# Border between two feed-forward layers: operand sums formed one stage earlier, two result quarters kept in PSUM, sixteen weight roundings moved to VectorE

## What was changed

- The four operand sums of the border keep their arithmetic, but y22 and y11 are no longer copied out: the result stays in the PSUM banks of products p7 and p2 (c22, c11), and the sums and splits read them there, one 128 x 448 tile at a time. y22 and y11 in SBUF now receive the sums.
- At the border each sum is issued before the split of the operand ahead of it. The weight sums of p5 and p6 of block 0 are issued two items before the end of layer 1, those of p3 and p7 between the splits.
- The order of the weight rows in the ring changes: the two rows of block 0 are loaded before the last two rows of layer 1's second matrix, and p5's eight rows are interleaved with p1's places.
- The weight sums and the first sums of activations of layer 1's second matrix are issued during its first matrix, and the fourth differences eight items earlier.
- The rounding of weight units 3 to 18 (`HI_ON_DVE`) is done on VectorE after the unit's activation, not on ScalarE.
- p4 of layer 1 and the first products of layer 2 wait for the readers of the kept banks.

```diff
@@ -106,31 +106,43 @@
     return "second1", ORDER[(n - GEMM2[1]) // PQ], (n - GEMM2[1]) % PQ
 
 
+def raw_rows(n):
+
+    stage, p, j = item_name(n)
+    if stage == "first":
+        return [n % MAT_UNITS]
+    if stage == "blocks":
+        rows = [LAYER_UNITS + j, LAYER_UNITS + j + HF]
+        return {"p5": rows[1:], "p7": rows, "p4": rows[1:]}.get(p, rows[:1])
+    return [LAYER_UNITS * (stage == "second1") + MAT_UNITS + q * PQ + j for q in QUARTERS[p]]
+
+
 def raw_tables():
 
-    rows, reads, last = [], [], {}
-    for n in range(ITEMS):
+
+    order = list(range(FIRST_UNITS - PQ))
+    for j in range(PQ):
+        order += [FIRST_UNITS - PQ + j, FIRST_UNITS + PQ + j]
+    order += [n for n in range(FIRST_UNITS, GEMM1 - 2) if not FIRST_UNITS + PQ <= n < FIRST_UNITS + 2 * PQ]
+    order += [GEMM1, GEMM1 - 2, GEMM1 - 1] + list(range(GEMM1 + 1, ITEMS))
+    rows, reads, last = [], {}, {}
+    for n in order:
         stage, p, j = item_name(n)
-        if stage == "first":
-            rows.append(n % MAT_UNITS)
-            reads.append([len(rows) - 1])
-        elif stage == "blocks":
-            if p == "p1":
-                rows += [LAYER_UNITS + j, LAYER_UNITS + j + HF]
-                r0 = len(rows) - 2
-            reads.append({"p5": [r0 + 1], "p7": [r0, r0 + 1], "p4": [r0 + 1]}.get(p, [r0]))
-        else:
-            base = LAYER_UNITS * (stage == "second1") + MAT_UNITS
-            reads.append([])
-            for q in QUARTERS[p]:
-                rows.append(base + q * PQ + j)
-                reads[-1].append(len(rows) - 1)
-        for r in reads[-1]:
-            last[r] = n
-    return rows, reads, last
+        if stage != "blocks":
+            reads[n] = list(range(len(rows), len(rows) + len(raw_rows(n))))
+            rows += raw_rows(n)
+        elif p == "p1":
+            both = [len(rows), len(rows) + 1]
+            rows += raw_rows(n + ORDER.index("p7"))
+            for k, one in enumerate(ORDER):
+                reads[n + k] = {"p5": both[1:], "p7": both, "p4": both[1:]}.get(one, both[:1])
+        for r in reads[n]:
+            last[r] = max(n, last.get(r, 0))
+    return rows, [reads[n] for n in range(ITEMS)], last
 
 
 RAW_ROWS, ITEM_RAWS, LAST_READER = raw_tables()
+HI_ON_DVE = [u + AHEAD for u in range(MAT_UNITS)]
 LO_ON_DVE = [n for l in range(2) for n in range(GEMM2[l] + PRE, GEMM2[l] + FULL2)]
 LO_ON_POOL = [n for n in range(ITEMS) if n not in LO_ON_DVE]
 SUM_ITEMS = [n for n in range(ITEMS) if item_name(n)[1] in SUMS]
...
@@ -251,6 +262,22 @@
         banks_of = [{p: [bank(order[i]) for i in places] for p, places in (
             ("p1", (0, 1, 2)), ("p5", (3, 4, 5)), ("p6", (6, 7, 0)), ("p3", (1, 2, 6)), ("p7", (3, 4, 5)),
             ("p2", (7, 0, 1)), ("p4", (2, 6, 3)))} for order in ((0, 1, 2, 3, 4, 5, 6, 7), (4, 5, 7, 0, 1, 2, 6, 3))]
+
+        c22, c11 = banks_of[0]["p7"], banks_of[0]["p2"]
+
+        def tiles(a):
+            return a if isinstance(a, list) else [a[:, t, :] for t in range(HC)]
+
+        def x_tiles(p):
+
+            if p in ("p3", "p1"):
+                return list(zip(x_parts_tiles(p, 0), x_parts_tiles(p, 1), {"p3": c22, "p1": c11}[p]))
+            return [(x_parts_of[p][0][:, :, :], x_parts_of[p][1][:, :, :],
+                     {"p7": y22, "p5": y12, "p6": y11, "p2": y21, "p4": y21}[p][:, :, :])]
+
+        def x_parts_tiles(p, i):
+            return tiles(x_parts_of[p][i])
+
         block_ring = (4, 5, 7, 0, 1, 2, 6, 3)
 
         def block_bank(i, p):
...
@@ -324,6 +352,12 @@
                 return (n - GEMM1) % (2 * RING) // 2, (n - GEMM1) % 2 * HC
             return (n if n < GEMM1 else n - GEMM2[1]) % RING, 0
 
+        def high_done(n):
+
+            if n in HI_ON_DVE:
+                return w_hi_dve, HI_ON_DVE.index(n) + 1
+            return w_hi_done, n + 1 - sum(m < n for m in HI_ON_DVE)
+
         def split_done(n):
 
             if n in LO_ON_DVE:
@@ -372,6 +406,10 @@
             if l and p in quarter:
                 there = quarter_done, 4 * (c - 1) + quarter[p]
             return rows_of[:, 2 * j:2 * j + 2, :], there
+
+        def xc_count(p):
+
+            return sum(HC if one in ("p3", "p1") else 1 for one in X_GROUPS[:X_GROUPS.index(p) + 1])
 
         def quarter_no(i, p):
             return 4 * i + ("p3", "p7", "p2", "p4").index(p) + 1
...
@@ -604,17 +642,20 @@
                     nc.scalar.activation(kept_p1[l][:, t, :], banks_of[l]["p1"][t], ACT.Copy).then_inc(p1_kept, 1)
 
             def x_high(p):
-                if p in ("p3", "p1", "p2"):
-                    act.wait_ge({"p3": y22_done, "p1": y11_done, "p2": y21_done}[p], HC)
-                else:
-                    act.wait_ge(x_sum_done, ("p7", "p5", "p6", "p4").index(p) + 1)
-                nc.scalar.activation(x_parts_of[p][0][:, :, :], x_source[p][:, :, :], ACT.Copy).then_inc(xc_hi_done, 1)
+                if p == "p2":
+                    act.wait_ge(y21_done, HC)
+                elif p not in ("p3", "p1"):
+                    act.wait_ge(x_sum_done, HC * (("p7", "p5", "p6", "p4").index(p) + 1))
+                for t, (hi, _, rows_of) in enumerate(x_tiles(p)):
+                    if p in ("p3", "p1"):
+                        act.wait_ge(y22_done if p == "p3" else y11_done, t + 1)
+                    nc.scalar.activation(hi, rows_of, ACT.Copy).then_inc(xc_hi_done, 1)
 
             def block_keep(i):
                 act.wait_ge(unit_done, product_no(i, "p1"))
                 if i == 0:
 
-                    act.wait_ge(xc_split, X_GROUPS.index("p5") + 1)
+                    act.wait_ge(xc_split, xc_count("p5"))
                 else:
                     act.wait_ge(h_done, quarter_no(i - 1, "p2"))
                 nc.scalar.activation(block_p1, block_bank(i, "p1"), ACT.Copy).then_inc(block_p1_kept, 1)
@@ -632,7 +673,8 @@
                     if n == 2 * PQ - 1:
                         keep(l)
                     w_high(GEMM2[l] + n)
-                    g_high(l, n)
+                    if l or n > PRE:
+                        g_high(l, n)
                     if l == 0 and n == 24:
                         x_high("p3")
                     if l == 0 and n == 26:
@@ -640,7 +682,8 @@
 
             def unit(u):
                 hidden(u)
-                w_high(u + AHEAD)
+                if u + AHEAD not in HI_ON_DVE:
+                    w_high(u + AHEAD)
 
             act.wait_ge(zero_set, 1)
             nc.scalar.activation(table_load[:, :], zero[:, :], ACT.Tanh).then_inc(table_loaded, 1)
@@ -659,12 +702,12 @@
                     w_high((s - 11) // 2)
             for u in range(units_ending_at(STEPS - 1)[0], FIRST_UNITS):
                 unit(u)
-                if u - MAT_UNITS in (6, 8, 10):
+                if u - MAT_UNITS in (6, 8, 10, 12):
                     g_high(0, (u - MAT_UNITS - 6) // 2)
             second(0)
+            x_high("p1")
             w_high(GEMM1)
             w_high(GEMM1 + 1)
-            x_high("p1")
             w_high(GEMM1 + 2)
             w_high(GEMM1 + 3)
             x_high("p5")
@@ -734,6 +777,12 @@
                 dve.wait_ge(act_done, u + 1)
                 nc.vector.scalar_tensor_tensor(out=unit_hidden(u), in0=act_g[:, u % 2, :], scalar=1.0, in1=unit_bank(u),
                                                op0=ALU.subtract, op1=ALU.max).then_inc(g_done, 1)
+
+            def w_high(n):
+                dve.wait_ge(*loaded(ITEM_RAWS[n][0]))
+                if place_user(n) is not None:
+                    dve.wait_ge(*done(place_user(n)))
+                nc.vector.tensor_copy(w_part(w_hi, n), w_source(n)).then_inc(w_hi_dve, 1)
 
             def first_difference(l, c):
                 if l == 0:
...
@@ -814,18 +863,23 @@
 
                 dve.wait_ge(pair_done, product_end(l, p))
                 for t in range(HC):
-                    nc.vector.tensor_tensor(dst[:, t, :], kept[:, t, :], banks_of[l][p][t], ALU.add).then_inc(there, 1)
+                    ps = banks_of[l][p][t]
+                    nc.vector.tensor_tensor(ps if dst is None else dst[:, t, :], kept[:, t, :], ps, ALU.add).then_inc(there, 1)
 
             def x_low(p):
-                dve.wait_ge(xc_hi_done, X_GROUPS.index(p) + 1)
-                nc.vector.tensor_tensor(x_parts_of[p][1][:, :, :], x_source[p][:, :, :], f32(x_parts_of[p][0][:, :, :]),
-                                        ALU.subtract).then_inc(xc_split, 1)
+                dve.wait_ge(xc_hi_done, xc_count(p))
+                for hi, lo, rows_of in x_tiles(p):
+                    nc.vector.tensor_tensor(lo, rows_of, f32(hi), ALU.subtract).then_inc(xc_split, 1)
 
             def x_sum(dst, a, b, op):
-                nc.vector.tensor_tensor(dst[:, :, :], a[:, :, :], b[:, :, :], op).then_inc(x_sum_done, 1)
+                if isinstance(a, list) or isinstance(b, list):
+                    for d, one, other in zip(tiles(dst), tiles(a), tiles(b)):
```

(66 more changed lines are left out.)

## What the kernel has to compute

```python
scores = cap * np.tanh(scale * np.matmul(q, k.transpose(0, 1, 3, 2)) / cap)
attn = np.exp(scores - np.max(scores, axis=-1, keepdims=True))
attn = attn / (np.sum(attn, axis=-1, keepdims=True) + 1e-09)
x = np.matmul(attn, v)                       # heads put side by side: 896 x 768
h = x @ w_in                                 # layer 1
x = np.where(h > 0.0, h, np.exp(np.minimum(h, 0.0)) - 1.0) @ w_out
h = x @ w2_in                                # layer 2
out = np.maximum(0.01 * h, h) @ w2_out
```

## The kernel as it stood

| | |
|---|---|
| time, median of 3 runs (lowest to highest) | 608.24 us (606.3 to 609.17) |
| profiled execution: time, span | 605.08 us, 603.3 us |
| TensorE matmul (PE) busy | 556.1 us, 92% |
| VectorE (DVE) busy | 469.8 us, 78% |
| ScalarE (ACT) busy | 357.0 us, 59% |
| GpSimd (POOL) busy | 285.9 us, 47% |
| DMA queue of the loads and stores | 66.51 MB, 36.1% of 16 engines' span |

### One profiled run, no edit

The page is one execution under the profiler, slowest core; times in us unless marked ns, Lnnn a source line. Parts: engine busy times, 40 slices in busy tenths (PEclk is TensorE's granted clock), DMA queues, the critical chain, the costliest instruction groups (busy, mean ns, idle before and its releaser), DMA issues. The chain is left out here.

```text
span 603.3 us, 8512 instructions
## 1 busy us (share of the span) xinstructions
PE 556.1 (92%) x2856; PEld 500.4 (83%) x2856; DVE 469.8 (78%) x712; ACT 357.0 (59%) x607; POOL 285.9 (47%) x301
## 2 busy tenths in 40 slices
PE   4786799879998999999999999769999999999997
PEld 3675588768887899999999999659999997899997
DVE  5887778876776413699898999779998868999881
ACT  5997888898888454655554455434444544654440
POOL 6888988888876566554000003545565640000000
PEclk9999999999999999999999999889999999999999
DMA  5353334565422233333743432103211134446241
GB/s 167 100 167 112 87 96 107 141 177 120 106 84 59 61 117 105 118 105 104 263 134 118 167 104 79 52 5 90 65 52 53 54 104 157 158 156 205 84 143 67
DMA packets 34171, 67.05 MB, mean 111 GB/s; under 512 B 6864, under 2 KB 18768, under 8 KB 34128
## 3 DMA queue, kind: packets, MB, share of 16 engines
q1 hardware_dynamic: 34128, 66.51, 36.1%
HBM read 63.70 MB, written 2.80 MB: 110 GB/s over the span
## 5 line engine op out<-in xcount | busy, mean ns | idle before, releaser
L516 POOL TENSOR_TENSOR w_lo<-w_raw,w_hi 128x768 fp32r<-128x768 f32 (+1 forms) x62 | 101.8, 1644 | 151.6 <-ACT w_hi L580 150.9
L580 ACT ACTIVATE w_hi<-s_sum 128x768 fp32r<-128x768 f32 (+1 forms) x64 | 43.9, 686 | 75.4 <-DVE s_sum L806 51.9
L580 ACT ACTIVATE w_hi<-w_raw 128x768 fp32r<-128x768 f32 (+1 forms) x80 | 59.1, 741 | 33.0 <-PE o_ps L1026 15.7
L560 ACT ACTIVATE soft<-soft,neg_max 112x448 f32<-112x448 f32 x96 | 63.2, 665 | 1.7 <-DVE soft L704 1.7
L704 DVE TENSOR_SCALAR_CACHE_REDUCE soft<-soft,neg_abs 112x448 f32<-112x448 f32 x96 | 60.6, 668 | 2.2 <-ACT soft L550 1.9
L711 DVE TENSOR_TENSOR p_lo<-probs_t,p_hi 112x896 fp32r<-112x896 f32 x38 | 41.4, 1090 | 18.9 <-ACT p_hi L569 18.8
L516 POOL TENSOR_TENSOR w_lo<-s_sum,w_hi 128x384 fp32r<-128x384 f32 x32 | 38.4, 1219 | 32.5 <-ACT w_hi L580 32.5
L550 ACT ACTIVATE soft<-scores 112x896 f32<-112x896 f32 x47 | 43.1, 916 | 13.8 <-PE scores L994 13.8
L1024 PE MATMUL mlp_ps<-x_hi,w_hi 128*128 128x448 f32 x132 | 49.4, 374 | 0.0
L1007 PEld LDWEIGHTS probs_t<-ident,soft 112*112 112x112 f32 x304 | 32.0, 138 | 19.9 <-issue 14.9
L1007 PE MATMUL probs_t<-ident,soft 112*112 112x112 f32 x304 | 37.3, 267 | 11.9 <-DVE p_lo L711 11.0
(11 more groups left out here) (218 smaller groups left out, 1709.8 us busy)
## 6 DMA issues: line engine op xcount, KB each, us to landing
w_raw<-w_units SPq DMA_DIRECT2D x120, 384.0 KB, 3.1
q_raw<-qT SPq DMA_DIRECT2D x24, 224.0 KB, 2.8
k_raw<-kT SPq DMA_DIRECT2D x24, 224.0 KB, 2.6
v_raw<-v_rows SPq DMA_DIRECT2D x24, 112.0 KB, 2.8
inv_all<-inv_rows SPq DMA_DIRECT2D x24, 112.0 KB, 3.2
y_t<-y_out SPq DMA_DIRECT2D x12, 224.0 KB, 2.9
inv_rows<-row_inv SPq DMA_DIRECT2D x24, 1.8 KB, 2.7
cap_col<-cap_value SPq DMA_DIRECT2D x1, 0.5 KB, 4.2
```

Source lines behind the costliest of these rows:

```text
L516: pool.tensor_tensor(w_part(w_lo, n), w_source(n), f32(w_part(w_hi, n)), ALU.subtract).then_inc(w_lo_pool, 1)
L560: nc.scalar.activation(soft[0:QT, b, t, :], soft[0:QT, b, t, :], ACT.Exp, bias=neg_max[:, c, t:t + 1], scale=-1.0, accum_out=row_sum[:, h ...
L580: nc.scalar.activation(w_part(w_hi, n), w_source(n), ACT.Copy).then_inc(w_hi_done, 1)
```

## On the chip

The kernel now needs 0.66% more time.

| | before | after |
|---|---|---|
| time, median of 15 runs (lowest to highest) | 606.99 us (605.16 to 609.77) | 611.62 us (608.29 to 613.68) |
| profiled execution: time, span | 605.08 us, 603.3 us | 611.9 us, 610.1 us |

The ratio is 1.0066 (95% interval 1.0048 to 1.0084): the change makes the kernel slower by 0.7%. The two profiled executions lie 6.8 us apart, which is more than the medians' 4.6 us, so not all that the traces differ in belongs to the change.

A forecast was written before the change was run, and what follows sets the result against it. The prediction took TensorE to bound the kernel, so only its ended waits count: 608.2 us less 0.3 us at the border and 2 us in attention gives about 605.9 us, range 601.5 to 609.5 us.

The forecast's parts named there:

- 0.3 us at the border: Border of the layers: the gap before p6 closes but reopens before p2; -0.3 us, anywhere from -4 to +1.5 us.
- 2 us in attention: Attention: VectorE's roundings fill its idle time, p_lo comes 0.1 to 0.4 us sooner in some eleven steps; about -2 us.
- the other way: Border and attention: block 1's rows land 2 us later still, VectorE's roundings delay p_lo; about 611.5 us; slower had chance 0.14.
- the gap before p6: Border: TensorE's 3.15 us wait closes, as p6's operand is ready some 3.5 us sooner, but it reopens before p2.
- p4's gap: Border: TensorE's 5.8 us wait before p4 stays, since p4's operand is last in the same chain.
- the landing of those loads: Border: block 1's weight loads start at 385 to 386.5 us, take 3.29 us and land at 389.7 us.

## Looking back

### Why the prediction was wrong

The prediction was 605.9 us, a gain of 2.3 us made of 0.3 us at the border and 2 us in attention. The kernel takes 611.62 us and is 0.7% slower.

**Main cause.** The slowdown comes from work moved in time outside the border, in three parts: sixteen weight roundings moved to VectorE, early sums and a new row order at the start of layer 1's second matrix, and layer 2's fourth differences moved ahead. With all three undone the ratio to the kernel before is 0.9960 (0.9939 to 0.9981) and not 1.0066 (1.0048 to 1.0084). So together they cost about 1.1%, some 6.4 us (give or take 1.7 us, by the two intervals), and what is left of the change, the border above all, gives back 2.4 us. How the 6.4 us divide is only roughly known. Undone one at a time from the changed kernel, the roundings bring the ratio to 1.0026 (about 2.4 us), the fourth differences to 1.0041 (1.5 us), the start of layer 1's second matrix to 1.0051 (0.9 us). Put alone into the kernel before, the roundings give 1.0020 and the fourth differences 1.0018. All five point the same way, but each interval reaches about 0.002 to either side: those of the three undone parts touch or overlap the changed kernel's, and those of the two put in alone hold 1. The roundings are likely the largest part; they are not most of it by these runs.

**Attention: the step that failed.** I let VectorE round weights in the 0.92 us that it stood idle ahead of p_lo, at 0.5 to 0.9 us each, had p_lo come 0.1 to 0.4 us sooner in each of eleven steps, and put -2 us on it. In the changed kernel's trace attention ended 2.6 us later. Three things were left out.

First, units 1 and 2 end in the same step, so two roundings stand ahead of one p_lo. Second, VectorE's rounding waits for a GpSimd operation that is running: 0.55 us alone, 1.43 and 1.85 us in that step. In the changed kernel's trace the second began at 129.05 us and ended at 130.90 us, 0.4 us after GpSimd's split at 130.49 us. Of the sixteen roundings in that trace eight began while a GpSimd operation was running, and each of them ended 0.41 or 0.42 us after it; the other eight took 0.55 to 0.56 us. The Trainium skill, "SBUF — State Buffer", section "Who interferes with whom", says that VectorE's casts in a 2-port mode and GpSimd share a pair of ports, and that the later one blocks until the first is done; the trace agrees, with 1.85 us beside 0.55 us. That p_lo came 1.5 us late against the one before it, in all four traces with roundings ahead of p_lo, and in none with them on ScalarE. Third, GpSimd waits for these roundings, and other chains of attention wait for GpSimd: with the roundings moved behind p_lo the kernel took 620.75 us (ratio 1.0219), since the denominators of the softmax came late and VectorE stood idle 4.90 us for them.

How far p_lo lies behind the same one of the kernel before, in us (they are numbered from 0 to 47; the two roundings stand ahead of number 31):

| | 30 | 31 | 33 | 35 | 47 |
|---|---|---|---|---|---|
| changed kernel | 0.1 | 1.6 | 2.9 | 2.4 | 2.6 |
| kernel before with the roundings alone | -0.5 | 0.9 | 2.2 | 1.7 | 1.8 |
| the three parts undone, roundings on ScalarE | 1.0 | 1.0 | 2.6 | 2.6 | 2.6 |
| roundings alone undone | 0.1 | 0.1 | 0.1 | 0.1 | 0.1 |

So the two roundings account for the 1.5 us up to number 31. The next 1.3 us go most likely to TensorE's clock. Behind the wait for number 31 its granted clock fell to 0.5 (1.2 GHz) for 3.4 us, and it fell there for 3.4 to 6.8 us in all four traces where the roundings stand ahead of p_lo and that wait was 3.2 us. It also fell in two of the five traces with the roundings on ScalarE, where the wait was 1.8 us: there p_lo lost 1.6 and 1.5 us, and nothing in the other three. So a fall of the clock can come without the roundings. That they make it likelier fits the executions without a trace: the mean granted clock was 0.981 over 45 executions of four kernels with the roundings ahead of p_lo, and 0.984 over 105 with them on ScalarE, 63 of these of the kernel before. On a span of 600 us that is, by estimate, 1.5 to 2 us lost where TensorE is busy.

From number 33 on the lag shrank by 0.3 us only, and not by the 2 us that I had counted on. The p_lo behind a single rounding did come 0.1 to 1.0 us sooner after the one ahead of it, but the next p_lo, with no rounding, came 0.4 to 1.0 us later. ScalarE's busy time fell from 357.0 to 345.5 us, and that bought nothing: its idle time ahead of p_hi rose from 16.5 to 23.3 us.

The prediction did name the other way, VectorE's roundings delaying p_lo and block 1's weight rows landing 2 us later still, for about 611.5 us. That the measured 611.62 us is so near is chance: the delay was there, but the rows landed sooner than forecast, and two stages below that the sum put at nothing took part.

**The border: mechanism right, size off.** I said that the gap before p6 would close and reopen before p2, since block 1's weight rows now wait in the ring for GpSimd's splits of block 0, and that p4's gap would stay. In the changed kernel's trace p6's gap is gone, TensorE waits 2.3 us before p2 and 5.6 us before p4, and VectorE stands idle 2.35 us for a weight load. I put -0.3 us on it, within -4 to +1.5 us; with the three other parts undone the kernel gains 2.4 us, and in the changed kernel's trace p4 starts 20.0 us into layer 2's first matrix and not 22.1 us. The mis-sized term is the landing of those loads. I let them start 4 to 5.6 us into layer 2's first matrix and block 1's sums begin at 8.9 us. The two splits of block 0 that they wait for took 1.02 us (2.31 us in the kernel before) and 2.25 us (1.97 us before), the loads started 1.4 and 3.7 us into it, and the sums began at 6.7 us. With block 0's rows put back in their old places as well, the load wait is gone, the wait before p2 fell from 2.6 to 0.4 us, and the ratio goes from 0.9960 to 0.9932; the intervals of these two overlap.

**Layer 2's second matrix: not looked at.** The fourth differences were moved in the code that both layers share. Layer 1 had room for them, as its weight sums had moved away, and layer 2 had not. Ahead of the addition of p6's results VectorE works without a pause (0.95, 0.95 and 1.09 us per item, an item each 2.74 us) to catch up with TensorE (3.66 us per item). Two differences of 1.09 us now come ahead of that addition, and TensorE waits for it:

```profile
545.79 0.37 PE L1086 MATMUL mlp_ps<-g_last,w_lo 128*128 128x448 f32 x1
548.10 0.47 PE L1084 MATMUL mlp_ps<-g_last,w_hi 128*128 128x448 f32 x1 [1.93 <-DVE u_last L867]
```

With these moved back for layer 2 alone, the wait was gone, and the ratio was 1.0041. In the kernel before, TensorE's step at this place is 0.29 us in place of 0.20 us: the addition ended just when TensorE needed it, so any VectorE work added ahead of it had to show. The matrix took 3.5 us longer in the changed kernel's trace. The wait is worth 1.8 us of that, as two traces with the same wait show (106.5 us against 104.7 us); the other 1.7 us come from a granted clock of 0.57 from 549 to 553 us, right behind the wait, which these two do not have.

**Start of layer 1's second matrix: not looked at.** p5's eight rows now go through the ring of four ahead of p1's last ones, and p1's first weights come late: TensorE, which ran without a gap there, waits 0.4 us in the changed kernel and 0.7 to 1.3 us in three experiments that keep this part. With the part put back the wait was gone, and the ratio was 1.0051. The matrix took 2.1 us longer in the changed kernel's trace, which is a slower pace of TensorE in that execution, 207 in place of 203 ns per matmul (last section), and not the wait: three other kernels with this part wait longer there and run at 203 ns.

### What to carry to other kernels

When work moves to an engine that seems to have idle time, look at the step with the most of it, not the usual one, and at who else waits for its result: here two roundings in one step, stretched by a neighbour engine, cost more than the others saved. Where stages share code, read the rows of every stage that runs it: an operation moved for one layer landed in a full stretch of the other. And price an engine's work in a rearranged stretch as a range, not by its duration in the old neighbourhood: the same split of block 0's weights took 2.3 us before and 1.0 us after the change. A wait of TensorE can also cost more than its length, by a stretch at the lower clock behind it: 1.7 us behind a wait of 1.9 us in one trace, nothing in two others.

### What the runs showed of the hardware that was not expected

TensorE has two steady paces at the same granted clock. Layer 1's second matrix, the same 504 matmuls, before and after (windows: length, then busy us of PE, PEld, DVE, ACT, POOL, granted clock, DMA share, GB/s):

```profile
278.70:381.00 102.30, 102.30 (x506) 94.83 (x505) 93.21 (x102) 52.32 (x65) 8.33 (x6) 1.00 0.41 135
```

```profile
281.84:386.26 104.42, 104.42 (x505) 94.87 (x506) 91.38 (x111) 53.09 (x70) 10.12 (x7) 1.00 0.31 103
```

The matmuls follow each other at 203 ns in the first and at 207 ns in the second, both at a granted clock of 1.00, the higher of the two levels (2.4 GHz). The slower pace began at a restart of TensorE after a wait and lasted until a later wait or, in one trace, to the end, in six of the ten traces, for some 50 to 115 us at a time, which costs 1 to 2 us; it also began at places that the edit of that kernel does not touch. In the four traces with a stall ahead of this matrix one ran at 207 ns behind it, in the six without one none did. What chooses the pace was not found. It may be part of why the executions of one kernel lie far apart (604.16 to 611.57 us in one set of 23 of the kernel before), and one trace alone can't price a change of 2 us.
